# A fused retention, mixture-of-experts and dense kernel: gates stored by three tiles, experts one and two scaled at their results, the last expert and first dense tiles in another order

### Which function is being tuned?

```
# attention: B=2, H=8, S=768, D=64
state = gamma * state + k_t (outer) v_t;  y_t = q_t @ state / sqrt(D)
x = y as (1536, 512)
# experts: E=8, D=512, F=1024, capacity = 384
logits = x @ w_gate;  expert_idx = argmax(logits);  gate_w = softmax(logits)[expert_idx]
disp[e, pos] = x of the tokens of expert e, in token order
y = relu(disp @ w1[e]) @ w2[e]
out[i] = gate_w[i] * y[expert_idx[i], pos[i]]
# dense: 512 -> 2048 -> 512
h = out @ w_in
g = (a0 + a1 h + a2 h^2 + a3 h^3) / (1 + |b0||h| + |b1|h^2 + 1e-6)
result = g @ w_out
```

### What does the change do?

- The gates are stored in four stores of three tiles each, three of them in the attention loop; the last follows gates that ScalarE and VectorE now make ahead of the first expert's split rows.
- Expert two (x = 1) is scaled at its result as expert one is. Its rows go to the transposes ungated, and its transposes wait only for the gather of the rows. GpSimd gathers the gates of expert one before those of expert two.
- SyncE issues the first expert's w1 pieces one tile later, w1 of expert two after the last gate store (it was inside the last attention tiles), and w2 of expert two without waiting for the gather of its rows.
- The last index matmul moves from the first expert's counts to the end of the last tiles.
- The loop over the experts is unrolled. In the last expert the down product's order is changed so that its last quarter of hidden units comes later, and high and low parts of w_in and w_out for the first dense tiles are made at other places.

```diff
--- before.py
+++ after.py
@@ -763,11 +766,11 @@
             pe_x_stored(range(2, KD))
             pe_x_late(2, range(KD))
             pe_index(t - 1)
+            pe_index(t)
 
         def pe_counts():
-            pe_index(NT - 1)
...
@@ -849,6 +852,7 @@
             dve_lane(late)
             dve_put(late)
             dve_logits_apart(late + 1)
+            dve_gate(late)
             dve_choose(late + 1)
             dve_logits_apart(late + 2)
             dve_place(late + 1)
@@ -860,12 +864,13 @@
             dve_put(late + 1)
             dve_lane(late + 2)
             dve_put(late + 2)
-            dve_xL_first()
+            for t in range(late + 1, NT):
+                dve_gate(t)
+            dve_xL_first(0)
             dve_index()
+            dve_xL_first(1)
             dve_crowd()
             dve_first_half(2 * WC - 1)
-            for t in range(late, NT):
-                dve_gate(t)
...
@@ -947,43 +952,51 @@
         def pool_gates(x, dst, s_gate):
 
             e = nc.gpsimd
-            e.wait_ge(s_gd, 32)
+            e.wait_ge(s_gd, 16 * (1 + NT // LAST))
             for s, n in enumerate(ROWS):
                 c = x * ST + s
                 e.indirect_dma_start(dst[0:n, s:s + 1], None, gdram[:, :],
                                      bass.IndirectOffsetOnAxis(ap=index[0:n, c:c + 1], axis=0)).then_inc(s_gate, 16)
 
-        def act_weigh(r, i, par):
-
-            e = nc.scalar
-            e.wait_ge(r.xd, (i * 2 + (par + 1)) * (NMAIN * 16))
-            e.wait_ge(r.gd, (i * 2 + par) * (NMAIN * 16))
+        def act_weigh(r, x):
+
+            e = nc.scalar
+            e.wait_ge(r.xd, (x + 1) * (NMAIN * 16))
...
+        def dve_ones():
+            nc.vector.memset(causal, 1.0).then_inc(s_spread, 1)
+
+        def dve_spread(x):
+
+            e = nc.vector
+            e.wait_ge(s_gate[x], 16 * NMAIN)
+            wait(e, s_full, x)
             for s, n in enumerate(ROWS):
                 a = s * P
-                e.tensor_scalar(spread[0:n, a:a + n], ident[0:n, 0:n], gate0[0:n, s:s + 1], None, ALU.mult).then_inc(s_spread, 1)
-
-        def pe_scale0():
-
-            e = nc.tensor
-            e.wait_ge(s_spread, 1 + NMAIN)
+                e.tensor_scalar(spread[0:n, a:a + n], ident[0:n, 0:n], gate_first[x][0:n, s:s + 1], None,
+                                ALU.mult).then_inc(s_spread, 1)
+
+        def pe_scale(x):
+
+            e = nc.tensor
+            e.wait_ge(s_spread, 1 + (x + 1) * NMAIN)
             for s, n in enumerate(ROWS):
                 a = s * P
                 last = e.matmul(bank[6][:, a:a + n], causal[0:n, :], spread[0:n, a:a + n], start=True, stop=True)
             last.then_inc(s_full, 1)
 
-        def dve_scale0():
-
-            e = nc.vector
-            e.wait_ge(s_full, 1)
-            e.tensor_copy(scale0[:, :], bank[6][:, 0:W]).then_inc(s_scale0, 1)
+        def scaled(x, b):
+
+            return 3 * x + b + 1
+
+        def dve_scale(x):
+
+            e = nc.vector
+            e.wait_ge(s_full, x + 1)
+            e.tensor_copy(scale[x][:, :], bank[6][:, 0:W]).then_inc(s_scale, 1)
...
@@ -1013,7 +1026,10 @@
         def pe_x(r, i, par):
 
             e = nc.tensor
-            e.wait_ge(r.xg, (i * 2 + par) * NMAIN)
+            if i * 2 + par == 1:
+                e.wait_ge(r.xd, 2 * (NMAIN * 16))
+            else:
+                e.wait_ge(r.xg, (i * 2 + par - 1) * NMAIN)
             wait(e, r.xL, (i * 2 + par) * NMAIN)
...
@@ -1094,8 +1109,8 @@
                     e.wait_ge(s_flag, 2)
                 if first and g == 2:
                     e.wait_ge(r.wL[0], WC)
-                if isinstance(i, int) and i * 2 + par == 1 and g == 1:
-                    e.wait_ge(s_scale0, 1)
+                if i * 2 + par in (1, 2) and g == 1:
+                    e.wait_ge(s_scale, scaled(i * 2 + par - 1, 0))
...
+        def down_part(m, kfs):
+
+            for kf in kfs:
+                cols = slice(kf * DM + m * P, kf * DM + (m + 1) * P)
+                last = two(down_pair[m // 2][:, m % 2, :], T1[:, 0, cols], T1[:, 1, cols], hHL[:, :, kf, :],
+                           kf == 0, kf == KF - 1)
+            return last
+
+        def pe_down(r, i, par):
 
             e = nc.tensor
...
+            if i * 2 + par < 2:
+                pe_scale(i * 2 + par)
+
+        def pe_down_last(r, i, par):
+
+            e = nc.tensor
+            e.wait_ge(r.wL[1], (i * 2 + (par + 1)) * WC)
+            wait(e, r.ys, (i * 2 + (par - 1)) * KD + 2)
+            for kf in range(0, KF - 2, 2):
+                e.wait_ge(r.hL, lows(i, par, kf // 2))
+                down_part(0, (kf, kf + 1))
+            down_part(1, range(KF - 2))
+            e.wait_ge(r.hL, lows(i, par, HF - 1))
+            for m in range(2):
+                down_part(m, (KF - 2, KF - 1)).then_inc(r.mm2, 1)
+            wait(e, r.ys, (i * 2 + par) * KD)
+            for m in range(2, KD):
+                down_part(m, range(KF)).then_inc(r.mm2, 1)
...
+            x = i * 2 + par
+            if x + m == 0:
                 e.wait_ge(s_clear, 1)
-            e.wait_ge(r.yl, (i * 2 + par) * KD + (m + n))
-            if isinstance(i, int) and i + par == 0:
-                e.tensor_tensor(yt[b][:, :, :], down_pair[b][:, :, 0:W], yt[b][:, :, :], ALU.add).then_inc(s_scale0, 1)
-                e.wait_ge(s_scale0, b + 2)
+            e.wait_ge(r.yl, x * KD + (m + n))
+            if x < 2:
+                e.tensor_tensor(yt[b][:, :, :], down_pair[b][:, :, 0:W], yt[b][:, :, :], ALU.add).then_inc(s_scale, 1)
+                e.wait_ge(s_scale, scaled(x, b + 1))
                 e.tensor_tensor(xs[:, m:m + n, bass.ds(start, W)], yt[b][:, :, :],
-                                scale0[:, None, :].to_broadcast([P, 2, W]), ALU.mult).then_inc(r.ys, n)
+                                scale[x][:, None, :].to_broadcast([P, 2, W]), ALU.mult).then_inc(r.ys, n)
...
-        def experts(e, r, step):
-
-            n = r.steps // 2
-            for par in range(2):
-                step(0, par, True)
-            with e.Fori(1, n - 1) as i:
-                for par in range(2):
-                    step(i, par, True)
-            for par in range(2):
-                step(n - 1, par, par == 0)
+            return e.value_load(window[0:1, i * 2 + par:i * 2 + par + 1, 0], min_val=0, max_val=NTOK)
+
+        def experts(r, step):
+
+            for x in range(r.steps):
+                step(x // 2, x % 2, x + 1 < r.steps)
...
+        def pe_experts(r, last):
             def step(i, par, more):
-                pe_up(r, i, par, isinstance(i, int) and i + par == 0)
                 if more:
+                    pe_up(r, i, par, i + par == 0)
                     pe_x(r, *following(i, par))
-                    pe_down(r, i, par, True)
+                    pe_down(r, i, par)
                 else:
-                    pe_down(r, i, par, False, between)
-            experts(nc.tensor, r, step)
+                    last()
+                    pe_up(r, i, par)
+                    pe_down_last(r, i, par)
+            experts(r, step)
...
-                act_weigh(r, *following(i, par))
+                if i + par:
+                    act_weigh(r, i * 2 + par + 1)
...
-                if isinstance(i, int) and i + par == 0:
-                    dve_spread()
+                if i + par == 0:
+                    dve_ones()
                 for c in range(WC):
+                    if c == WC // 2 and i * 2 + par < 2:
+                        dve_spread(i * 2 + par)
                     dve_split(r, *following(i, par), 0, c)
-                if isinstance(i, int) and i + par == 0:
+                if i + par == 0:
                     behind_first()
+                if i * 2 + par < 2:
+                    dve_scale(i * 2 + par)
...
@@ -1569,9 +1607,12 @@
             act_hH(r, i, par, 1)
             act_hH(r, i, par, 2)
             act_hH(r, i, par, 3)
-            act_win_ready(ready, 0)
-            act_win_ready(ready, 1)
+            for part in range(2):
+                act_win_ready(ready, 0, part)
+            act_wout_ready(ready, 2)
+            act_win_ready(ready, 1, 0)
             act_yt(r, i, par, 0, 2)
+            act_win_ready(ready, 1, 1)
             for kk in range(2):
                 act_x2H_ready(ready, kk)
             for m in range(2, KD):
@@ -1588,19 +1629,22 @@
             dve_sum(r, i, par, 1)
             dve_split(r, i, par, 1, 3)
             dve_hL(r, i, par, 1)
-            for c in range(2, WC):
-                dve_sum(r, i, par, c)
-                dve_hL(r, i, par, c)
+            dve_sum(r, i, par, 2)
+            dve_hL(r, i, par, 2)
+            dve_wout_ready(ready, 2)
+            dve_sum(r, i, par, 3)
+            dve_hL(r, i, par, 3)
+            dve_wout_ready(ready, 3)
+            start = dve_start(r, i, par)
             dve_win_ready(ready, 0)
-            start = dve_start(r, i, par)
-            dve_win_ready(ready, 1)
```

(159 more changed lines are left out.)

17 lines of the change are left out of this document (2 added, 15 removed).

### What did one profiled run look like?

How to read it: one execution, slowest core, us unless ns; L and a number is a source line. 1 busy time by engine, 2 the same in 40 slices (tenths; PEclk the granted TensorE clock), 3 DMA queues, 4 the chain that set the end, 5 groups by cost and what they waited for, 6 DMA issues and landing times.

```text
span 544.1 us, 9093 instructions
## 1 busy us (share of the span) xinstructions
PE 509.9 (94%) x3300; PEld 439.3 (81%) x3300; DVE 438.3 (81%) x836; ACT 329.2 (61%) x528; POOL 103.3 (19%) x110
## 2 busy tenths in 40 slices
PE   7989989099999999999999999999999999999994
PEld 5867869099999999998887877888888888888883
DVE  3688877089687696698779999999878997878793
ACT  2555545148568586597558775767565667565661
POOL 3434441467430330300000000003000002100002
PEclk9999999599999999999999999999999999999999
DMA  9999973693874854945040000002000000100002
GB/s 190 220 231 239 279 281 55 221 379 101 273 234 168 311 183 160 310 146 198 3 156 1 0 2 0 1 0 79 1 1 0 1 0 29 51 0 1 0 1 78
DMA packets 63072, 62.34 MB, mean 115 GB/s; under 512 B 43443, under 2 KB 43955, under 8 KB 63028
## 3 DMA queue, kind: packets, MB, share of 16 engines
q1 hardware_dynamic: 58900, 54.57, 33.0%
q0 software_dynamic: 3008, 6.85, 4.0%
q10 hardware_dynamic: 1120, 0.35, 0.3%
HBM read 55.43 MB, written 6.32 MB: 114 GB/s over the span
## 4 chain that ended last, share of the span: by engine, by line
PE 70%; DMA 9%; DVE 8%; ACT 5%; issue 3%; POOL 2%; SPq 1%; POOLq 0%; DVEq 0%; ACTq 0%
PE up_low L1064 7%; PE up_low L1065 7%; PE up_low L1066 6%; PE middle L1070 5%; PE yrows L1070 4%; PE yrows L1064 3%; PE yrows L1066 3%; PE yrows L1065 3%; PE up_high L1064 3%; PE up_high L1066 3%; PE up_high L1065 3%; PE up_low L1070 3%; PE up_high L1070 3%; DMA kin<-in_k_dram 3%; PE middle L1071 2%
## 5 line engine op out<-in xcount | busy, mean ns | idle before, releaser
L935 DVE TENSOR_TENSOR T<-raw,T 128x1024 fp32r<-128x1024 f32 x60 | 71.5, 1222 | 22.5 <-ACT T L929 22.3
L929 ACT ACTIVATE T<-raw 128x1024 fp32r<-128x1024 f32 x60 | 60.4, 1066 | 27.3 <-PE yrows L1071 27.3
L1807 POOL DMA_INDIRECT out_dram<-xs,rec x12 | 13.4, 1114 | 301.4 <-ACT xs L1795 298.7
L1064 PE MATMUL up_low<-x2H,T 128*128 128x512 f32 x172 | 67.4, 392 | 1.3 <-DVE pa L1746 0.7
L1065 PE MATMUL up_low<-xsL,T 128*128 128x512 f32 x172 | 67.5, 392 | 0.0
L1066 PE MATMUL up_low<-x2H,T 128*128 128x512 f32 x172 | 66.9, 389 | 0.0
L1713 ACT ACTIVATE sq<-up_low 128x512 f32<-128x512 f32 x43 | 25.5, 594 | 54.5 <-PE up_low L1066 54.4
L1733 DVE SCALAR_TENSOR_TENSOR wa<-sq,coef,wa 128x512 f32<-128x512 f32 (+1 forms) x49 | 36.5, 745 | 25.2 <-ACT wa L1715 25.2
L1725 ACT ACTIVATE rc<-wa,cst 128x512 f32<-128x512 f32 (+1 forms) x49 | 35.1, 716 | 33.3 <-DVE wa L1733 31.7
L1070 PE MATMUL middle<-hHL,T 128*128 128x448 f32 x128 | 42.6, 387 | 0.6 <-DVE hHL L1145 0.6
L1070 PE MATMUL up_high<-xHL,T 128*128 128x448 f32 x128 | 41.5, 376 | 0.0
(11 more groups left out here) (225 smaller groups left out, 1358.4 us busy)
## 6 DMA issues: line engine op xcount, KB each, us to landing
raw<-in_moe_w_dram SPq DMA_DIRECT2D x14, 2048.0 KB, 10.1
raw<-in_moe_w_dram SPq DMA_DIRECT2D x8, 512.0 KB, 5.4
w_out_raw<-in_moe_w_out_dram SPq DMA_DIRECT2D x4, 1024.0 KB, 10.0
qin<-in_q_dram SPq DMA_DIRECT2D x12, 256.0 KB, 5.4
kin<-in_k_dram SPq DMA_DIRECT2D x12, 256.0 KB, 5.7
vin<-in_v_dram SPq DMA_DIRECT2D x12, 256.0 KB, 5.8
xbuf<-xt SPq DMA_DIRECT2D x12, 256.0 KB, 4.1
w_in_raw<-in_moe_w_in_dram SPq DMA_DIRECT2D x1, 2048.0 KB, 9.6
```

Source lines behind the costliest of these rows:

```text
L929: e.activation(WT[w][:, 0, cols], raws[par][:, w, cols], ACT.Copy).then_inc(r.wH[w], 1)
L935: e.tensor_tensor(WT[w][:, 1, cols], raws[par][:, w, cols], WT[w][:, 0, cols].bitcast(F32), ALU.subtract).then_inc(r.wL[w], 1)
L1064: nc.tensor.matmul(out_, aL, bH, start=start, stop=False)
L1807: e.indirect_dma_start(out[:, :], bass.IndirectOffsetOnAxis(ap=rec2[:, n, 2:3], axis=0), o_rows(bk, s), None).then_inc(s_out[s], 16)
```

### How long did it take before?

| what | value |
|---|---|
| time, median of 3 runs | 548.93 us (543.78, 549.51, 548.93) |
| profiled execution, own time | 545.9 us |
| its span in the trace | 544.1 us |
| TensorE (PE) busy | 509.9 us, 94% |
| VectorE (DVE) busy | 438.3 us, 81% |
| ScalarE (ACT) busy | 329.2 us, 61% |
| GpSimd (POOL) busy | 103.3 us, 19% |
| HBM traffic | 61.75 MB, 114 GB/s over the span |

### What was predicted before the run?

TensorE, busy 94% of the span, was taken as the bound, so its idle time counted. Terms 10.5 + 1 + 2 + 1.5 - 1 gave 14 us off: 531.9 us from the profiled execution, 534.9 from the median; forecast 533, range 526 to 541.

### Faster or slower?

The edit cost 0.62% of the run time.

The changed kernel takes 549.62 us (median of 19 runs, 546.0 to 553.44), the kernel before 546.54 us (median of 19 runs, 541.48 to 549.51). The ratio is 1.0062, 95% interval 1.0036 to 1.0087: it is slower by 0.6%, where 533 us was forecast. The profiled execution has a span of 547.8 us, against 544.1 us before.

The account below looks back on a forecast made before the run.

Parts of the forecast that it names:

- the three early stores: In the attention stage, where DMA is full: three small gate stores may cost 1 us.
- the 9.95 us of the one store: Gate store from 88.09 us, in the chain before expert two's transposes; the change was to take that chain off the path.
- the big store is gone from beside the gather: At the gather of expert two's rows: no big store beside it, but three or more 2 MB weight loads; about 2 us wait left.
- The wait for the gates: Before expert two's transposes: TensorE's 12.8 us wait shrinks to about 2 us, as they need only rows; 10.5 us gained.
- The clock: After the long wait: clock 0.56 for 4 us loses about 1.5 us; 1 us of it counted back.
- The moved loads: At expert one's early row gather: the 2 MB load beside it comes later, ending TensorE's 2.5 us wait and slow clock; 2 us.
- The last expert and the first dense tiles: Small TensorE waits there of 0.6 to 1.0 us each, 3.7 us together; 1.5 us gained.
- The rival: Weight loads delay rows and gates, TensorE waits 10 us again, 4-byte stores stretch attention; 552 us; slower by over 1%: 0.02.

### Why was the prediction wrong?

**The main cause: four gate stores of neighbouring 4-byte pieces where there was one.** The prediction priced the three early stores at 1 us, as a little more traffic in a stage where DMA is full. That step failed: they cost about 15 us. With one store for all twelve tiles and the rest of the change kept, the kernel took 534.32 us instead of 549.62. The original kernel with nothing but its store cut into four took 563.64 us, against 547.49 for the original beside it. Behind each store the DMA engines, all sixteen and for every queue, nearly stop for 7 to 11 us: together they moved 4 GB/s from 40 to 48 us in the changed kernel, with three loads asked for. The k tile behind the first store came 12.76 us after its issue. TensorE waited 7.2 us for it at one time, and the granted clock was 0.50 from 49 to 52 us. The first expert's up product started at 94.96 us instead of 84.26. This loss swallowed a gain that the other parts did bring.

**What sets the price is that the pieces are neighbours, not their number or size.** Three extra stores of the same gates to a scratch tensor, each 4-byte piece 64 bytes from the next, left the time at 534.74 us; the same stores with the pieces adjacent gave 548.53 us. Only these two distances were tried, 4 and 64 bytes. And a store of 1536 pieces held the engines for about as long (7 us in the original kernel, 11 us in the one with one store) as one of 384 (7 to 11 us), so cutting a store in four cuts nothing and pays four times. The Trainium skill, "DMA: Bandwidth & Descriptors", Specifications, says that a transfer below 512 B makes the DMA engine read, modify and write. The trace agrees only in part: pieces of 4 bytes are below that size in both scratch runs, and only the adjacent ones were slow. That writes into the same short stretch of DRAM wait for each other is what these runs suggest; it is not shown, as no run looked into the memory itself.

**Where the profile before already hinted at it.** The prediction read the 9.95 us of the one store as the length of that store, which the change would take off the path. Its pieces had left by 91 us, and the half of expert two's row gather that was issued at 88.11 us ended only at 98.3 us, 10.2 us later, with no other load asked for. From 93 to 98 us the engines moved 11 GB/s; as nothing but this gather was asked for, the low rate alone proves little, but the slow gather does. The prediction saw that date and blamed the size of the store ("the big store is gone from beside the gather"). It should have read it as a hold-up that touches every transfer nearby, and so priced a store in attention at the loads that stand behind it.

**Another queue is hit too.** The gather is on GpSimd's queue, the store on SyncE's. The gather's second half took 3.22 us with nothing beside it and 10.2 us with the store beside it. The same page of the Trainium skill, Queues, rings and completion order, says that a DMA's semaphore increment lands only after every earlier write of its DMA engine, across its queues. The traces don't contradict this, but it isn't the whole of it: with one store for all tiles the gather moved none of its data from 79 to 90 us either, so more than its last signal was held back.

**The wait for the gates: right in kind, wrong in size.** The forecast was that scaling expert two at its result takes the wait of 12.8 us away but for 2 us, so 10.5 us. The wait for gates did go. In the changed kernel 6.0 us of waiting for rows stayed, in the kernel with one store 9.4 us, so the term was worth 6.8 and 3.4 us. The prediction left 2 us for three or more weight loads beside the gather and counted the store as gone from there. But the last gate store still stood in front of the rows, and the moved weight loads came on top: with one store the gather's second half took 16.41 us, where it took 10.2 us in the original kernel, which had the store beside it and no weight load. When store and loads were both held back until the rows had landed, that wait was zero, and 8.4 us of waiting came 20 us later, behind a weight load that took 18.80 us behind the store, for 536.94 us in all. No run moved the weight loads alone.

**The clock: no gain.** One microsecond was counted back from a shorter wait. But the waits that were left dropped the clock all the same: it was 0.56 from 108 to 112 us in the original kernel, 0.51 from 112 to 117 us in the changed kernel and 0.51 from 96 to 101 us with one store, each time just behind the wait for the rows.

**The moved loads: half of the gain was not in the sum.** 2 us were forecast for the weight load that no longer runs beside the early gather. With one store, the first up product started at 76.18 us, 8.1 us before the original's 84.26. The early gather's second half landed 4.1 us after its issue instead of 7.2, TensorE's wait of 2.5 us for it is gone, and the clock stayed at 1.00 from 60 to 80 us. That is the forecast term. The rest lies earlier: TensorE was busy 27.48 of the first 30 us instead of 26.21, and 29.38 of the next 30 instead of 26.38, and its waits for k, 3.4 us in the original kernel, are gone. The prediction had no term for these. That the later w1 pieces and the later 2 MB load bring all this is likely but not shown, as no run put them back.

**The last expert and the first dense tiles: too large.** 1.5 us were forecast. From expert one's down product to the dense layer 162.39 us became 162.18 us, and from there to the end 272.14 became 271.91: 0.4 us together. TensorE's longer waits in that stretch did shrink, from 3.7 to 1.9 us in total, and most of that didn't reach the end.

**The rival was named, but at the wrong price and odds.** The prediction's way to the other side ended at 552 us: the 4-byte stores stretch attention by several microseconds, and the weight loads hold back the gather until TensorE waits for 10 us. The first half is what happened, with 10.7 us. The wait was 6.0 us, and the store was part of its cause. A change within 1%, which is what came (0.6% slower), was given 5 in 100, as the price of such a store was put at 1 us and not read from what stood still around the one that was in the trace. That the kernel with one store took almost the forecast time (534.32 against 533 us) is luck: 3.4 instead of 10.5 us and 8.1 instead of 2 us happen to make up for each other.

### What carries over to other kernels?

Before a small scattered store is cut up or moved earlier, look at the DMA line and the GB/s behind the one that is there: if all queues go quiet after its last packet has left though transfers are asked for, each new store brings that quiet time again, and in a stage that is fed by DMA it lands on the path. Here it paid to put the pieces 64 bytes apart, or to keep to one store; one such store where nothing is queued behind it was not tried. And a wait that ends on "the gather" may be the fault of the write in front of it: when only the order was changed, the wait moved to the next thing in the line.

### What did the runs show of the hardware that was not expected?

- Stores of neighbouring 4-byte pieces held all sixteen DMA engines for 7 to 11 us, at 4 to 52 GB/s, after the pieces themselves had left in 1 to 2 us; 384 pieces held them about as long as 1536. Packets of 4 KB took up to 7 us meanwhile (in the changed kernel, behind its fourth store), where 0.16 us is usual. With 64 bytes from piece to piece the same store left 192 GB/s in the stretch behind it instead of 34.
- The hold-up crosses queues: a gather of 96 rows on GpSimd's queue took 10.2 us beside such a store of SyncE's and 3.22 us without it; with weight loads on SyncE's queue as well it took 16.41 us.
